# The second expert product from seven block products, over token blocks, with the gates on its left side

**Trace summary.** The page is one execution under the profiler, slowest core; times in us unless marked ns, Lnnn a source line. Parts: engine busy times, 40 slices in busy tenths (PEclk is TensorE's granted clock), DMA queues, the critical chain, the costliest instruction groups (busy, mean ns, idle before and its releaser), DMA issues.

```text
span 1031.3 us, 13778 instructions
## 1 busy us (share of the span) xinstructions
PE 1000.4 (97%) x5580; PEld 891.4 (86%) x5580; DVE 331.5 (32%) x629; ACT 272.7 (26%) x723; POOL 269.9 (26%) x261
## 2 busy tenths in 40 slices
PE   7999999979999999999999999999999999999998
PEld 6777777779999999999999999999999999999997
DVE  6788877761222112221222122221222122212221
ACT  6888888841111111111111111111111111111110
POOL 6677777766000004600000064000000820000000
PEclk9999999999999999999999999999999999999999
DMA  3222222413000001300000022000000200000000
GB/s 100 76 75 74 76 75 75 129 62 106 1 1 1 1 1 55 109 1 1 1 1 1 1 82 83 1 1 1 1 1 1 82 1 31 31 1 31 31 31 31
DMA packets 30846, 37.62 MB, mean 36 GB/s; under 512 B 22208, under 2 KB 22208, under 8 KB 30784
## 3 DMA queue, kind: packets, MB, share of 16 engines
q1 hardware_dynamic: 30784, 36.74, 11.6%
HBM read 32.02 MB, written 4.72 MB: 36 GB/s over the span
## 4 chain that ended last, share of the span: by engine, by line
PE 89%; ACT 6%; DVE 3%; issue 1%; POOL 1%; POOLq 0%; DVEq 0%
PE banks L651 39%; PE banks L732 39%; PE banks L612 3%; PE banks L633 3%; ACT probs L362 2%; PE banks L593 2%; ACT pT_hi L368 2%; PE banks L595 1%; DVE neg_max L448 1%; ACT x_moved L374 1%; DVE pT_lo L462 1%; PE banks L645 1%; DVE x_sum L472 1%; PE banks L667 1%; POOL w_lo L326 0%
## 5 line engine op out<-in xcount | busy, mean ns | idle before, releaser
L732 PE MATMUL banks<-w_hi,h 128*128 128x512 f32 x1152 | 389.7, 392 | 0.0
L487 DVE SCALAR_TENSOR_TENSOR h<-banks,h 128x384 fp32r<-128x384 f32 x192 | 107.1, 558 | 644.3 <-ACT h L386 644.2
L386 ACT ACTIVATE h<-banks 128x384 fp32r<-128x384 f32 x192 | 94.5, 492 | 706.0 <-PE banks L651 706.0
L651 PE MATMUL banks<-x_lo,w_hi 128*128 128x384 f32 x768 | 259.0, 337 | 3.7 <-POOL w_lo L326 2.9
L651 PE MATMUL banks<-x_hi,w_hi 128*128 128x384 f32 x768 | 259.1, 337 | 0.0
L651 PE MATMUL banks<-x_hi,w_lo 128*128 128x384 f32 x768 | 258.0, 336 | 0.0
L732 PEld LDWEIGHTS banks<-w_hi,h 128*128 128x128 f32 x1152 | 216.2, 188 | 40.3
L732 PE MATMUL banks<-w_lo,h 128*128 128x512 f32 x576 | 227.5, 395 | 0.0
L323 POOL TENSOR_SCALAR w_hi<-w_raw 128x1024 fp32r<-128x1024 f32 x32 | 33.6, 1050 | 499.7 <-PE banks L732 499.7
L651 PEld LDWEIGHTS banks<-x_lo,w_hi 128*128 128x128 f32 x768 | 144.3, 188 | 12.7 <-POOL w_lo L326 3.3
L651 PEld LDWEIGHTS banks<-x_hi,w_lo 128*128 128x128 f32 x768 | 144.2, 188 | 8.3
(11 more groups left out here) (61 smaller groups left out, 629.8 us busy)
## 6 DMA issues: line engine op xcount, KB each, us to landing
w_raw<-w SPq DMA_DIRECT2D x32, 512.0 KB, 3.4
qk_raw<-qk SPq DMA_DIRECT2D x15, 608.0 KB, 4.7
v_raw<-v SPq DMA_DIRECT2D x32, 160.0 KB, 2.7
out<-total SPq DMA_DIRECT2D x18, 256.0 KB, 2.1
qk_raw<-qk SPq DMA_DIRECT2D x1, 320.0 KB, 2.8
qk_raw<-qk SPq DMA_DIRECT2D x1, 288.0 KB, 3.4
gate_raw<-gates SPq DMA_DIRECT2D x1, 36.0 KB, 2.6
```

The costliest lines, as they stand in the source:

```text
L386: nc.scalar.activation(h_hi[g % 2], banks[:, bank, 0:UNIT], ACT.Relu).then_inc(h_hi_ready, 1)
L487: nc.vector.scalar_tensor_tensor(h_lo[g % 2], banks[:, bank, 0:UNIT], 0.0, h_hi[g % 2].bitcast(F32), ALU.max, ALU.subtract).then_inc(h_lo_ ...
L651: last = nc.tensor.matmul(banks[:, bank, 0:UNIT], a[g][:, 0, c * P:(c + 1) * P], b[:, at:at + UNIT], start=c == 0 and i == 0, stop=c == KC ...
L732: last = nc.tensor.matmul(banks[:, t, :], a[g % 2][:, rows], b[g][:, 1, :], start=g == 0 and i == 0, stop=g == GROUPS - 1 and i == 2)
```

**Old kernel.**

| | us |
|---|---|
| median of three runs | 1034.45 |
| the profiled execution | 1033.05 |
| its span | 1031.3 |
| PE busy in the span | 1000.4 (97%) |
| DVE, ACT, POOL busy | 331.5, 272.7, 269.9 |
| HBM read, written | 32.02 MB, 4.72 MB |

**Computes.**

```python
x = attention(q, k, v)          # 4 batches, 8 heads, 576 tokens, 64 wide; mask by blocks of 64
x = x as (2304 tokens, 512)
p = probs / (probs.sum(-1) + 1e-9)          # 2304 x 4 experts
out = zeros(2304, 512)
for e in range(4):
    h = maximum(x @ w1[e], 0)               # w1[e]: 512 x 1024
    out += p[:, e:e+1] * (h @ w2[e])        # w2[e]: 1024 x 512
```

**Patch.** The token blocks are outside now (four of 512 tokens and one of 256), and for each block 16 stages (four experts with four stages of 256 hidden features) run inside. Per stage, `up` makes two groups of 128 features through one bank. VectorE applies ReLU and the gate at once, so that the hidden values A carry the gate and the products of all four experts can be added in PSUM. A (tokens by features) and w2 (B, features by outputs) are each cut in 2 x 2 blocks; VectorE makes four sums of blocks of A and four of B, and `down` makes seven block products of 256 columns, each in three matmuls, summed in a PSUM bank of its own over all 16 stages. After a block the seven banks are combined into the output. All weights are loaded, rounded (ScalarE), summed (VectorE) and split (GpSimd) anew for each token block. The gates of a block are broadcast to all partitions and normalized there.

```diff
-    UNIT = 384
-    UNITS = N // UNIT
-    TILES = UNIT // P
+    UNIT = 512
     KC = DM // P
-    RAW = 4
-    EARLY = 4
-    STEPS = E * UNITS
+    HD = DM // 2
+    STAGES_OF_EXPERT = STAGES // E
+    token_blocks = [(at, min(UNIT, N - at)) for at in range(0, N, UNIT)]
+    BLOCKS = len(token_blocks)
+    STEPS = BLOCKS * STAGES
...
+        A11, S3, A12, A22, S1, S2, S4, A21 = range(8)
+        B11, B21, B22, T1, T2, T3, T4 = range(7)
+        RAW_B12, RAW_B11, RAW_B21, RAW_B22 = range(4)
+        BLOCKS_A, BLOCKS_B = 7, 7
...
+        PRODUCTS = ((1, A11, B11), (2, A12, B21), (7, S3, T3), (4, A22, T4), (5, S1, T1), (6, S2, T2), (3, S4, B22))
+        FIRST_PART = 4
+        P_BANK = {1: 0, 2: 1, 7: 2, 4: 4, 5: 5, 6: 6, 3: 7}
...
+        OUTS = 7
+        READ_BY = {2: 1, 6: 2, 7: 3, 4: 4, 5: 6, 3: 7}
...
+            def load_w1(s):
+                wait(sp, up_done, 2 * (s - 1))
+                sp.dma_start(w1_raw[s % 2][:, :, :], w1[s % STAGES]).then_inc(w1_loaded[s % 2], 16)
+            def load_w2(s):
+                wait(sp, w2_ready, 2 * (s - 1))
+                if s == 1:
+                    sp.wait_ge(x_done[LAST], PAIRS)
+                sp.dma_start(w2_raw[s % 2][:, :, :], w2[s % STAGES]).then_inc(w2_loaded[s % 2], 16)
...
+            def w1_lo_of(s):
+                pool.wait_ge(w1_hi_done, s + 1)
+                r = s % 2
+                nc.gpsimd.tensor_tensor(w1_lo[r][:, :, :], w1_raw[r][:, :, :], w1_hi[r][:, :, :].bitcast(F32),
+                                        ALU.subtract).then_inc(w1_ready, 1)
+            def w2_lo_of(s):
+                r = s % 2
+                wait(pool, product_done, products(s - 2) if s >= 2 else 0)
+                pool.wait_ge(w2_hi_done, 2 * s + 1)
+                nc.gpsimd.tensor_tensor(w2_lo[r][:, 0:T1, :], w2_raw[r][:, RAW_B11:, :],
+                                        w2_hi[r][:, 0:T1, :].bitcast(F32), ALU.subtract).then_inc(w2_ready, 1)
+                pool.wait_ge(w2_hi_done, 2 * s + 2)
+                nc.gpsimd.tensor_tensor(w2_lo[r][:, T1:, :], w2_sum[r][:, T1:, :],
+                                        w2_hi[r][:, T1:BLOCKS_B, :].bitcast(F32), ALU.subtract).then_inc(w2_ready, 1)
...
+            w1_lo_of(1)
+            w2_lo_of(0)
+            for r in range(2):
+                clear_zeros(r)
+            for s in range(1, STEPS):
+                if s + 1 < STEPS:
+                    w1_lo_of(s + 1)
+                w2_lo_of(s)
...
-            def hidden_hi(n, g):
-                step = GROUPS * n + g
-                act.wait_ge(up_done, step + 1)
-                wait(act, down_done, TILES * (step - 1))
-                bank = FIRST_UP_BANK if step == 0 else UP_BANK[g % 2]
-                nc.scalar.activation(h_hi[g % 2], banks[:, bank, 0:UNIT], ACT.Relu).then_inc(h_hi_ready, 1)
+            def w1_hi_of(s):
+                act.wait_ge(w1_loaded[s % 2], 16 * (s // 2 + 1))
+                nc.scalar.copy(w1_hi[s % 2][:, :, :], w1_raw[s % 2][:, :, :]).then_inc(w1_hi_done, 1)
+            def w2_hi_of(s):
+                r = s % 2
+                act.wait_ge(w2_loaded[r], 16 * (s // 2 + 1))
+                wait(act, product_done, products(s - 2) if s >= 2 else 0)
+                nc.scalar.copy(w2_hi[r][:, 0:T1, :], w2_raw[r][:, RAW_B11:, :]).then_inc(w2_hi_done, 1)
+                act.wait_ge(w2_summed, 4 * (s + 1))
+                nc.scalar.copy(w2_hi[r][:, T1:BLOCKS_B, :], w2_sum[r][:, T1:, :]).then_inc(w2_hi_done, 1)
+            def h_hi_of(s, part):
+                half = token_blocks[s // STAGES][1] // 2
+                r = s % 2
+                first, end, summed = ((A11, A12, 1), (A12, S1, 0), (S1, A21, 4))[part]
+                if part == 1:
+                    act.wait_ge(h_out, 2 * s + 2)
+                else:
+                    act.wait_ge(h_summed, 4 * s + summed)
+                if part == 0:
+                    wait(act, product_done, products(s - 2) if s >= 2 else 0)
+                nc.scalar.copy(h_hi[r][:, first:end, 0:half], h_sum[r][:, first:end, 0:half]).then_inc(h_hi_done, 1)
...
+            for s in range(STEPS):
+                begins = s > 0 and s % STAGES == 0
+                h_hi_of(s, 0)
+                if s > 0 and s + 1 < STEPS:
+                    w1_hi_of(s + 1)
+                if begins:
+                    keep_p1(s // STAGES - 1)
+                elif s > 0:
+                    w2_hi_of(s)
+                h_hi_of(s, 1)
+                h_hi_of(s, 2)
+                if begins:
+                    w2_hi_of(s)
+            keep_p1(BLOCKS - 1)
...
-            def hidden_lo(n, g):
-                step = GROUPS * n + g
-                bank = FIRST_UP_BANK if step == 0 else UP_BANK[g % 2]
-                dve.wait_ge(h_hi_ready, step + 1)
-                nc.vector.scalar_tensor_tensor(h_lo[g % 2], banks[:, bank, 0:UNIT], 0.0, h_hi[g % 2].bitcast(F32),
-                                               ALU.max, ALU.subtract).then_inc(h_lo_ready, 1)
+            def w2_sums(s):
+                r = s % 2
+                dve.wait_ge(w2_loaded[r], 16 * (s // 2 + 1))
+                wait(dve, product_done, products(s - 2) if s >= 2 else 0)
+                raw, sums = w2_raw[r], w2_sum[r]
+                nc.vector.tensor_tensor(sums[:, T1, :], raw[:, RAW_B12, :], raw[:, RAW_B11, :],
+                                        ALU.subtract).then_inc(w2_summed, 1)
+                nc.vector.tensor_tensor(sums[:, T3, :], raw[:, RAW_B22, :], raw[:, RAW_B12, :],
+                                        ALU.subtract).then_inc(w2_summed, 1)
+                dve.wait_ge(w2_summed, 4 * s + 1)
+                nc.vector.tensor_tensor(sums[:, T2, :], raw[:, RAW_B22, :], sums[:, T1, :],
+                                        ALU.subtract).then_inc(w2_summed, 1)
+                dve.wait_ge(w2_summed, 4 * s + 3)
+                nc.vector.tensor_tensor(sums[:, T4, :], sums[:, T2, :], raw[:, RAW_B21, :],
+                                        ALU.subtract).then_inc(w2_summed, 1)
+            def gates_of(b):
+                size = token_blocks[b][1]
+                g = [gate[b % 2][:, e, 0:size] for e in range(E)]
+                total_gate = gate_sum[:, 0:size]
+                steps = (E + 1) * b
+                dve.wait_ge(gate_loaded, 16 * E * (b + 1))
+                nc.vector.scalar_tensor_tensor(total_gate, g[0], 1e-9, g[1], ALU.add, ALU.add).then_inc(gate_step, 1)
+                for e in range(2, E):
+                    dve.wait_ge(gate_step, steps + e - 1)
+                    nc.vector.tensor_tensor(total_gate, total_gate, g[e], ALU.add).then_inc(gate_step, 1)
+                dve.wait_ge(gate_step, steps + E - 1)
+                nc.vector.reciprocal(total_gate, total_gate).then_inc(gate_step, 1)
+                dve.wait_ge(gate_step, steps + E)
+                for e in range(E):
+                    last = nc.vector.tensor_tensor(g[e], g[e], total_gate, ALU.mult)
+                last.then_inc(gate_step, 1)
+            def hidden(s, g):
+                b, e = s // STAGES, s % STAGES // STAGES_OF_EXPERT
+                size = token_blocks[b][1]
+                half = size // 2
+                r = s % 2
+                if g == 0:
+                    wait(dve, product_done, products(s - 2) if s >= 2 else 0)
+                    if s % STAGES == 0:
+                        dve.wait_ge(gate_step, (E + 1) * (b + 1))
+                    dst = h_sum[r][:, A11:A21 + 1:A21 - A11, 0:half]
+                else:
+                    dst = h_sum[r][:, A12:A22 + 1, 0:half]
+                dve.wait_ge(up_done, 2 * s + g + 1)
+                nc.vector.scalar_tensor_tensor(dst, banks[:, UP_BANK, 0:size].rearrange("p (n t) -> p n t", n=2), 0.0,
+                                               gate[b % 2][:, e, 0:size].rearrange("p (n t) -> p n t", n=2),
+                                               ALU.max, ALU.mult).then_inc(h_out, 1)
+            def h_sums(s, which):
+                half = token_blocks[s // STAGES][1] // 2
+                a = [h_sum[s % 2][:, n, 0:half] for n in range(BLOCKS_A + 1)]
+                if which == 0:
+                    dve.wait_ge(h_out, 2 * s + 1)
+                    nc.vector.tensor_tensor(a[S3], a[A11], a[A21], ALU.subtract).then_inc(h_summed, 1)
+                else:
+                    dve.wait_ge(h_out, 2 * s + 2)
+                    dve.wait_ge(h_summed, 4 * s + 1)
+                    nc.vector.tensor_tensor(a[S2], a[A22], a[S3], ALU.subtract).then_inc(h_summed, 1)
+                    nc.vector.tensor_tensor(a[S1], a[A21], a[A22], ALU.add).then_inc(h_summed, 1)
+                    dve.wait_ge(h_summed, 4 * s + 2)
+                    nc.vector.tensor_tensor(a[S4], a[A12], a[S2], ALU.subtract).then_inc(h_summed, 1)
+            def h_lo_of(s, part):
+                half = token_blocks[s // STAGES][1] // 2
+                r = s % 2
+                first, end = ((A11, A12), (A12, S1), (S1, A21))[part]
```

(255 more changed lines are left out.)

81 lines of the change are left out of this document (29 added, 52 removed).

**Predicted.** The prediction took TensorE to set the pace behind the attention, with the added work on the other engines hidden except in four places and 1 us at the end: 1034 - 45 + 75 = 1064 us, range 1032 to 1092.

**Effect.** New time over old: 1.2015, so slower.

The kernel takes 1242.64 us (median of four runs, 1241.4 to 1243.27), against 1033.79 us for the kernel before in runs beside it: a ratio of 1.2015, 95% interval 1.1991 to 1.2039. The change costs 209 us; forecast were 30.

The account below looks back on a forecast made before the run.

Parts of the forecast that it names:

- GpSimd has 6.6 us of work and VectorE 7 us in a step of 10.5 us, so both fit: Full step: GpSimd's weight remainders, 6.6 us, and VectorE's some 7 us each fit within TensorE's 10.5 us.
- TensorE saves 45 us: Matmuls behind the attention: first product keeps its columns (400 us), second falls to some 358 us, from 803 us together.
- 358 us for the second product: Second product on TensorE: goes from 1728 x 512 columns to 3024 x 256, some 358 us.
- The last block costs 27 us, at 7 us per step: Block of 256 tokens: TensorE needs 5.3 us per step, GpSimd still 6.6 with buffers free late; about 7, +27 us.
- Gates 20 us: Normalizing a block's gates: 8.6 us on VectorE before the next hidden values, one hidden bank; some 20 us in all mid-block.
- borders 18 us: Four block borders: weight sums follow hidden values on VectorE, then rounding, then 2.4 us of GpSimd; 4.5 us each, +18 us.
- the attention's end and the tail 10 us: At the attention's end first gates and weight remainders stand ahead, +9 us; the kernel's end adds 1 us.

**Why the prediction was wrong.**

**The main cause of the 209 us is that VectorE's operations with two SBUF inputs stand still while GpSimd subtracts.** With GpSimd kept about as busy but only writing, and nothing else changed, the kernel took 1097.81 us instead of 1242.64: 145 of the 209 us. VectorE's two sums of blocks of hidden values that had taken 1.76 and 2.34 us fell to 0.42 us each, and a full step from 12.38 to 10.52 us. The Trainium skill states this on the page "SBUF — State Buffer", section "Who interferes with whom": a VectorE instruction with two SBUF inputs contends with a GpSimd instruction that reads SBUF, but not with one that only writes it. This case agrees on both sides, 2.34 us against 0.42.

That the change would be slower was forecast rightly, but most of the loss came by a mechanism that the forecast did not have. Without it the kernel would still have been 34 us above the forecast of 1064 us and 6 above the top of its range, 1092: three of its terms, below, were also too small.

Point by point:

- **GpSimd has 6.6 us of work and VectorE 7 us in a step of 10.5 us, so both fit.** This is the step of the forecast that failed. The two loads were right one by one, but they were compared with the step separately, as if the engines were independent. They are not when both read SBUF, and the held operations lie in a ring: the remainders of the hidden values on VectorE, the next hidden values, the first sum, its rounding on ScalarE, the rounding of w1 behind it in ScalarE's queue, three subtractions on GpSimd, the sums held behind the last two of them, and the remainders again. With the first subtraction replaced by a filling that is 1.45 us shorter the step fell by 1.46 us; with four operations (1.4 us) taken off VectorE outside the ring it did not move, 12.38 us. One turn of the ring in the kernel after, VectorE's first sum in this step and the next:

```profile
505.23 0.42 DVE L681 TENSOR_TENSOR h_sum<-h_sum 128x256 f32<-128x256 f32 x1
...
517.60 0.42 DVE L681 TENSOR_TENSOR h_sum<-h_sum 128x256 f32<-128x256 f32 x1
```

  and ScalarE between them:

```profile
505.69 0.62 ACT L507 CAST h_hi<-h_sum 128x512 fp32r<-128x512 f32 x1 [2.50 <-PE banks L982]
506.21 1.05 ACT L486 CAST w_hi<-w_raw 128x1024 fp32r<-128x1024 f32 x1
```

  (ScalarE starts 0.04 us after the sum's end; the matmuls in the bracket, which it waits for too, had ended by 499 us.) GpSimd subtracts from 507.34 to 514.08, the last held sum ends at 514.37, the remainders run from 514.81 to 516.97, and the next first sum starts 12.37 us after the last.
- **The warning was in the profile before.** There VectorE normalized the gates, in operations of 18 elements, beside GpSimd's subtraction of weights. VectorE in the kernel before:

```profile
224.63 1.40 DVE L557 TENSOR_SCALAR gate_sum<-gate_sum 128x18 f32<-128x18 f32 x1
226.06 0.27 DVE L559 RECIPROCAL gate_inv<-gate_sum 128x18 f32<-128x18 f32 x1
226.37 3.18 DVE L562 TENSOR_TENSOR gate<-gate_raw,gate_inv 128x18 f32<-128x18 f32 x4
```

  and GpSimd:

```profile
223.65 2.35 POOL L326 TENSOR_TENSOR w_lo<-w_raw,w_hi 128x1024 fp32r<-128x1024 f32 x1
225.96 1.05 POOL L323 TENSOR_SCALAR w_hi<-w_raw 128x1024 fp32r<-128x1024 f32 x1
227.10 2.40 POOL L326 TENSOR_TENSOR w_lo<-w_raw,w_hi 128x1024 fp32r<-128x1024 f32 x1
```

  An operation on 18 elements that takes 1.40 us is not computing: it ends at 226.03, with the subtraction that ends at 226.00, and the four gate products end at 229.55, with the one that ends at 229.50. In that kernel it did not show in the time: TensorE was busy for 97% of the span, and VectorE's operations on hidden values took one of their two inputs from PSUM. The change moved most of them to two SBUF inputs.
- **TensorE saves 45 us.** Right, as far as full steps show it. A full step at TensorE's own pace is 10.52 us and a 256-column matmul follows the last by 0.12 us; 64 x 10.52 + 16 x 5.3 = 758 us against 803 before. The 5.3 us of a step of the last block are half of a full step, an estimate: no run had the last block at TensorE's pace. (The forecast's 358 us for the second product lies between 348, at 0.45 ns per column, and 363, at 0.12 us per matmul.)
- **The last block costs 27 us, at 7 us per step.** The place was right, the size was not: 10.16 us per step, 84 us over its 16 steps with the border in front of them. With GpSimd only writing it is still 49 us, 8.1 us per step on average behind the border. GpSimd's own row of about 6.6 us is part of that (TensorE waits for it there), and the granted clock was 0.91 from 1000 to 1080 us; what the rest is was not separated by a run.
- **Gates 20 us, borders 18 us, the attention's end and the tail 10 us.** The gates cost 41 us and the three borders between full blocks 26, counted as what their steps took above 10.52 us; with GpSimd only writing, 25 and 23. The normalizing of a block's gates took 8.1 us on VectorE in mid-block where 8.6 had been worked out (the reciprocal of 512 took 3.35 us, not 3.9), so its length was right. What had been left out is that a long wait costs TensorE its clock: with GpSimd only writing, behind a wait of 4.99 us it ran 6 us at a granted clock of 0.57, and the step lost 7.7 us. The rest, about 13 us, is the attention's end, the first step and the tail.
- **The account.** In the kernel after: -45 (TensorE), +89 (the other 55 full steps, most at 12.38 us instead of 10.52, a few shorter), +41 (gates), +26 (three borders), +84 (last block and its border), +13 (the rest, taken as what is left): 209 us. With GpSimd only writing: -45, +3, +25, +23, +49, +10: 65 us, the measured 1097.81 less 1033.07. So even without the hold the change would be slower; forecast, for engines that do not meet, were 30 us.

What stays open: why the order of work settles so that GpSimd's last two subtractions nearly always fall on the sums; an order in which they miss each other was not tried.

**What to carry to other kernels.**

When a change moves work to VectorE and GpSimd, do not weigh each against the step alone: mark which VectorE operations read two tensors from SBUF, and count those and GpSimd's reading instructions as one queue wherever they can meet. In the profile, look for groups of the same form and size with different means (0.42 and 2.34 us here), or a tiny operation that takes over a microsecond, and lay the two engines' timelines side by side: a hold ends when the other engine's instruction does. Before taking time off an engine, find whether the operation stands in the ring that sets the step; 1.4 us per step off VectorE, 79% busy, gave nothing in a full step here.

**What the runs showed of the hardware.**

A VectorE operation with two SBUF inputs waits out a whole GpSimd subtraction (0.42 us became up to 2.6), and does not wait for GpSimd's memsets of 0.95 us; one with a single SBUF input and one from PSUM took 687 ns on average, with half of its 128 operations lying partly beside a subtraction, and 691 ns in the kernel whose GpSimd only wrote. The hold goes the other way too: in the kernel after, a GpSimd subtraction of 768 elements that began at 446.71 us, 0.08 us behind the start of a VectorE remainder of 0.95 us with two SBUF inputs, took 2.54 us instead of 1.88. When two subtractions stood back to back, the waiting sum came in between: the next subtraction took 2.57 us (2.39 in the last block), and the next sum waited for that one. In the kernel before, a tensor-scalar operation with one SBUF input of 18 elements ended with the subtraction as well, after 1.40 us. A VectorE reciprocal of 512 elements per partition took 3.35 us, 6.5 ns per element.
